# Token transposes joined into the attention drain, a first-layer weight quarter split over two homes, and a filler matmul left out

### What does this kernel compute?

```python
# attention: queries pooled in pairs, 4 batches x 8 heads, 1152 keys, head size 64
q_pool = q.reshape(B, H, S // 2, 2, D).mean(axis=3)
attn = softmax(scale * q_pool @ k^T);  x = (attn @ v) laid out as (2304 tokens, 512)
# soft mixture of experts: 8 experts, 4 slots each, hidden size 1024
logits = x @ phi                                   # 2304 x 32
slot_input = softmax(logits, over tokens).T @ x    # 32 x 512
h = relu(slot_input[e] @ w1[e]);  slot_out[e] = h @ w2[e]      # for each expert e
y = softmax(logits, over slots) @ slot_out
# gated unit: n = y / rms(y) * rms_g;  out = (silu(n @ w_gate) * (n @ w_val)) @ w_out
```

### What does the change do?

- Two token-transpose jobs move from period 6 of the drain to period 2, and one stays at period 6 (`drain(0)`, `drain(1)`). The first eight jobs get a new order, the logits of tile 0 follow right behind them, and the wait for the last attention output (`O1`) stands there. The transposes go round over five PSUM banks instead of six, and the jobs are shared between ScalarE and VectorE by a list.
- The second quarter of the second group's w1, one load of 2 MB that waited for the slot sums of two tiles, becomes two loads of 1 MB, each behind one tile's sums.
- The fourth quarter was one load of 2 MB behind the first quarter's use of group 0's weights. Two of its four experts now go to a new tile, `w1_fourth`, in the region of `x_nat`, behind the last slot sums (`z_ready` 2); the other two stay where and when they were.
- `build_spread`, which writes to that region too, moves on VectorE from the row shares to behind the second group's copies of `hid_t`.
- The matmul `keep_clock` (two passes of 128x512) after the transposes of `comb` is gone.

```diff
--- before.py
+++ after.py
@@ -655,7 +655,7 @@
         def pair(at):
             for t in range(NTILE):
                 if (at.pair, t) == (NPAIR, 6):
-                    drain()
+                    drain(1)
                 for j in range(3):
                     job(at, JOBS.index(("main", t, j)))
                     if at.pair < NPAIR:
@@ -666,6 +666,8 @@
                     if (t, j) in EXTRA:
                         job(at, JOBS.index((EXTRA[t, j], t, j)))
                     if j == 1:
+                        if (at.pair, t) == (NPAIR, 2):
+                            drain(0)
                         for back in (0, 1):
                             if t + NTILE * back in PV:
                                 weighted(at, back, *PV[t + NTILE * back])
@@ -999,22 +1001,31 @@
     hid_t = mem.sb("hid_t", [P, FC, P], FP32)
     st_plain = mem.sb("st_plain", [P, KT, NS], FP32)
     st_scaled = mem.sb("st_scaled", [P, KT, NS], FP32)
+    spread_at = mem.at
+    w1_fourth = mem.sb("w1_fourth", [P, 2, F1], FP32)
+    mem.at = spread_at
     spread = mem.sb("spread", [P, 2, 4, 4, NS], F32R)
     gram = mem.sb("gram", [P, P], FP32)
     comb_t = mem.sb("comb_t", [P, SQ], FP32)
     product = mem.sb("product", [P, NI, B, NS], FP32)
     eps = mem.sb("eps", [P, 1], FP32)
     one_col = mem.sb("one_col", [P, 1], FP32)
-    assert mem.at <= mem.x_end
+    assert spread_at + 4 * 2 * F1 <= mem.at - 64 and mem.at <= mem.x_end
     upper = mem.slots_of_four[:, :, :, :]
-    w1_next = [w1_first[:, :, :], w1_second[:, :, :], w1_third[:, :, :], upper[:, :, 0, :]]
+    w1_next = [w1_first[:, :, :], w1_second[:, :, :], w1_third[:, :, :], None]
+
+    def w1_next_of(c, r):
+        if c < KT - 1:
+            return w1_next[c][:, r, :]
+        return w1_fourth[:, r, :] if r < 2 else upper[:, r, 0, :]
+
     w2_next = [upper[:, :, n, :] for n in (1, 2, 3)] + [mem.slots[4][:, :].rearrange("p (r n) -> p r n", r=4)]
 
     x_tiles = x_nat[:, :, :].rearrange("p i (b c d) -> p b i c d", b=B, c=HP)
 
 
     banks = mem.banks
-    NTB = 6
+    NTB = 5
     lt_soon, lt_late = banks[:, 6, 0:P * len(SOON)], banks[:, 7, 0:SQ - P * len(SOON)]
     l_ps = banks[:, 4:6, :].rearrange("p a n -> p (a n)")[:, 0:NI * P]
     z_soon, z_late, s_ps = banks[:, 1], banks[:, 2], banks[:, 3]
@@ -1033,7 +1044,19 @@
     z_step = sem("z_step")
     z_ready, z_out, s_ready = sem("z_ready"), sem("z_out"), sem("s_ready")
 
-    xt_jobs = [[(b, i)] for i in range(NF) for b in range(B)] + [[(0, NF), (1, NF)], [(2, NF), (3, NF)]]
+    xt_jobs = [[(0, 0)], [(1, 0)], [(2, 0)], [(0, 1)], [(1, 1)], [(3, 0)], [(2, 1)], [(3, 1)]] + [
+        [(b, i)] for i in range(2, NF) for b in range(B)] + [[(0, NF), (1, NF)], [(2, NF), (3, NF)]]
+    XT_BY_ACT = (0, 1, 2, 5, 6, 8, 10, 12, 14, 16)
+
+    def xt_by_act(n):
+        return n in XT_BY_ACT
+
+    def xt_count(n):
+
+        return sum(xt_by_act(m) == xt_by_act(n) for m in range(n + 1))
+
+    def xt_copied(pe, n):
+        pe.wait_ge(xt_out_a if xt_by_act(n) else xt_out_v, xt_count(n))
 
     def rows_of(i):
         return P if i < NF else TAIL
@@ -1048,27 +1071,31 @@
         return xt[i % 2] if i < NF else xt_tail
 
     def jobs_of(i):
-        return range(B * i, B * i + B) if i < NF else range(B * NF, B * NF + 2)
+        return [n for n, job in enumerate(xt_jobs) if job[0][1] == i]
 
     def slots_sync(sp):
         for r, tile in ((0, NF - 2), (2, NF - 1), (1, NF)):
             sp.wait_ge(lt_step, tile + 1)
             sp.dma_start(w1_next[2][:, r, :], mem.w1_v[4 + r, :, 2, :]).then_inc(w1_in[2], 16)
-        sp.wait_ge(z_step, 1)
-        sp.dma_start(w1_next[1], mem.w1_v[4:8, :, 1, :].rearrange("e p f -> p e f")).then_inc(w1_in[1], 16)
+        for tile in range(2):
+            sp.wait_ge(z_step, tile + 1)
+            sp.dma_start(w1_next[1][:, 2 * tile:2 * tile + 2, :], mem.w1_v[4 + 2 * tile:6 + 2 * tile, :, 1, :].rearrange(
+                "e p f -> p e f")).then_inc(w1_in[1], 16)
+        sp.wait_ge(z_ready, 2)
+        sp.dma_start(w1_fourth[:], mem.w1_v[4:6, :, 3, :].rearrange("e p f -> p e f")).then_inc(w1_in[3], 16)
         sp.wait_ge(slots_done, 1)
         sp.dma_start(w1_next[2][:, 3, :], mem.w1_v[7, :, 2, :]).then_inc(w1_in[2], 16)
 
-    FIRST_JOBS = 2
+    FIRST_JOBS = (range(0, 2), range(2, 3))
 
     def token_transposes(pe, n):
         i = xt_jobs[n][0][1]
         rows = rows_of(i)
         if n >= NTB:
-            pe.wait_ge(xt_out_v if n % 2 else xt_out_a, (n - NTB) // 2 + 1)
-        elif n == B - 1:
+            xt_copied(pe, n - NTB)
+        if (B - 1, 0) in xt_jobs[n]:
             pe.wait_ge(att.out_by_dve, att.normalised("O0"))
-        elif n == NTB - 1:
+        elif (B - 1, NF) in xt_jobs[n]:
             pe.wait_ge(att.out_by_dve, att.normalised("O1"))
         for m, (b, _) in enumerate(xt_jobs[n]):
             for c in range(KT):
@@ -1077,8 +1104,8 @@
                                            ident[0:rows, 0:rows])
         last.then_inc(xt_ready, 1)
 
-    def drain_tensor(pe):
-        for n in range(FIRST_JOBS):
+    def drain_tensor(pe, part):
+        for n in FIRST_JOBS[part]:
             token_transposes(pe, n)
 
     def slots_tensor(pe):
@@ -1086,9 +1113,11 @@
         def logits(i):
             if i == 0:
                 pe.wait_ge(small_in, 32)
-            done = (jobs_of(i)[-1] + 1) // 2
-            pe.wait_ge(xt_out_a, done)
-            pe.wait_ge(xt_out_v, done)
+                pe.wait_ge(att.out_by_dve, att.normalised("O1"))
+            for by_act in (True, False):
+                mine = [n for n in jobs_of(i) if xt_by_act(n) == by_act]
+                if mine:
+                    xt_copied(pe, mine[-1])
             rows = rows_of(i)
             for c in range(KT):
                 for b in range(B):
@@ -1097,9 +1126,10 @@
                                             start=(c == 0), stop=(c == KT - 1), tile_position=(0, 32 * b))
             last.then_inc(lt_step, 1)
 
-        for n in range(FIRST_JOBS, B):
+        for n in range(FIRST_JOBS[1].stop, 2 * B):
             token_transposes(pe, n)
-        for i in range(1, NI):
+        logits(0)
+        for i in range(2, NI):
             for n in jobs_of(i):
                 token_transposes(pe, n)
             logits(i - 1)
@@ -1122,7 +1152,7 @@
         exp_transposes(SOON, 0)
         logits(NF)
         pe.wait_ge(e_out_a, 1)
-        slot_sums(0, z_soon)
+        slot_sums(0, z_soon).then_inc(z_step, 1)
         pe.wait_ge(peak_spread, 1)
         nc.tensor.matmul(top_ps, same_slot[:], peak_by[:, :, :].rearrange("p g b -> p (g b)"), start=True, stop=True
                          ).then_inc(top_ready, 1)
@@ -1166,7 +1196,7 @@
                     banks[:, n % NTB, 0:rows * KT * count].rearrange("p (b c t) -> p c b t", b=count, c=KT))
 
     def slots_scalar(act):
-        for n in range(0, len(xt_jobs), 2):
+        for n in XT_BY_ACT:
             xt_job_out(act, nc.scalar.copy, n).then_inc(xt_out_a, 1)
         act.wait_ge(peak_done, 1)
         nc.scalar.activation(exp_t[:, 0:P * len(SOON)], lt_soon, ACT.Exp, bias=minus_peak[:, 0:1],
@@ -1212,8 +1242,9 @@
                                     ALU.mult).then_inc(peak_done, 1)
             return nc.vector.tensor_scalar(peak_by[:, part, :], row_group[:], peak[:, part:part + 1], None, ALU.mult)
 
-        for n in range(1, B * NF, 2):
-            xt_job_out(dve, nc.vector.tensor_copy, n).then_inc(xt_out_v, 1)
+        for n in range(B * NF):
+            if not xt_by_act(n):
+                xt_job_out(dve, nc.vector.tensor_copy, n).then_inc(xt_out_v, 1)
         peak_of(0, lt_soon, len(SOON))
         xt_job_out(dve, nc.vector.tensor_copy, B * NF + 1).then_inc(xt_out_v, 1)
         peak_of(1, lt_late, NI).then_inc(peak_spread, 1)
@@ -1256,7 +1287,6 @@
         dve.wait_ge(row_step, 1)
         nc.vector.tensor_tensor(cflat, lflat, tok_a[:, :].unsqueeze(2).broadcast_to([P, NI * B, NS]),
                                 ALU.subtract).then_inc(row_shifted, 1)
-        build_spread(dve)
         dve.wait_ge(row_exp, 1)
         nc.vector.tensor_reduce(tok_a[:], cflat, axis=AX.X, op=ALU.add).then_inc(row_step, 1)
         dve.wait_ge(row_step, 2)
@@ -1434,7 +1464,7 @@
         val_v = w_val.rearrange("(c p) n -> c p n", p=P)
         wo_v = w_out.rearrange("(f p) n -> p f n", p=P)
         sp.wait_ge(w1_used, 1)
-        sp.dma_start(w1_next[3], mem.w1_v[4:8, :, 3, :].rearrange("e p f -> p e f")).then_inc(w1_in[3], 16)
+        sp.dma_start(upper[:, 2:4, 0, :], mem.w1_v[6:8, :, 3, :].rearrange("e p f -> p e f")).then_inc(w1_in[3], 16)
         for n in range(4):
 
             if n < 2:
@@ -1471,11 +1501,8 @@
 
     @block.tensor
     def _(pe):
-        att.tensor(pe, lambda: drain_tensor(pe))
+        att.tensor(pe, lambda part: drain_tensor(pe, part))
         slots_tensor(pe)
-
-        def keep_clock():
-            nc.tensor.matmul(banks[:, 2, :], ident[:], hid_t[:, 0:4, :].rearrange("p f q -> p (f q)"), start=True, stop=True)
 
```

(6 more changed lines are left out.)

### What did one profiled run look like?

The page is one execution under the profiler, slowest core; times in us unless marked ns, Lnnn a source line. Parts: engine busy times, 40 slices in busy tenths (PEclk is TensorE's granted clock), DMA queues, the critical chain, the costliest instruction groups (busy, mean ns, idle before and its releaser), DMA issues.

```text
span 789.9 us, 16123 instructions
## 1 busy us (share of the span) xinstructions
PE 776.1 (98%) x5247; PEld 581.4 (74%) x5247; DVE 469.4 (59%) x909; ACT 461.5 (58%) x875; POOL 187.6 (24%) x249
## 2 busy tenths in 40 slices
PE   8999999999999999999999999999998999999998
PEld 7777777787777777777777777767333888888886
DVE  5766667666676766766667666664514645454443
ACT  4776666776666767677676766663104644343433
POOL 5351422514225143151331512000000650000000
PEclk9999999999999999999999999999999999999999
DMA  8529856383463744637447344939999101010111
GB/s 223 137 68 264 234 130 136 87 197 84 125 149 78 191 90 120 157 77 184 93 116 166 76 117 101 347 111 367 316 411 408 66 1 54 0 54 7 48 42 39
DMA packets 77958, 112.01 MB, mean 142 GB/s; under 512 B 45408, under 2 KB 47456, under 8 KB 76384
## 3 DMA queue, kind: packets, MB, share of 16 engines
q1 hardware_dynamic: 77760, 111.24, 49.4%
q10 hardware_dynamic: 160, 0.26, 0.1%
HBM read 71.37 MB, written 4.72 MB: 96 GB/s over the span
## 4 chain that ended last, share of the span: by engine, by line
PE 94%; DMA 3%; DVE 1%; issue 1%; ACT 0%; SPq 0%; DVEq 0%; ACTq 0%
PE banks L521 24%; PE banks L584 21%; PE banks L617 20%; PE banks L1668 19%; DMA weights<-in_moe_w 2%; PE banks L1588 2%; PE banks L1592 2%; PE banks L1553 1%; PE banks L1076 1%; PE banks L1514 1%; DMA q_in<-in_q 1%; PE banks L1116 1%; PE banks L1095 1%; PE banks L651 1%; PE banks L1562 0%
## 5 line engine op out<-in xcount | busy, mean ns | idle before, releaser
L584 PE MATMUL banks<-k_stack,q_stack 128*128 128x384 f32 x960 | 275.8, 377 | 2.1 <-DVE q_stack L801 1.6
L772 ACT COPY pt<-banks 128x384 f32<-128x384 f32 x288 | 138.2, 480 | 152.7 <-PE banks L521 152.6
L521 PE MATMUL banks<-ident,probs 128*128 128x128 f32 x1296 | 219.5, 278 | 0.4 <-ACT probs L744 0.3
L521 PEld LDWEIGHTS banks<-ident,probs 128*128 128x128 f32 x1296 | 156.5, 140 | 67.8 <-issue 41.9
L744 ACT ACTIVATE probs<-banks,neg_max 128x1152 f32<-128x1152 f32 x144 | 175.9, 1222 | 7.4 <-DVE neg_max L841 3.0
L617 PE MATMUL banks<-pt,v_in 128*64 128x320 f32 (+1 forms) x1152 | 167.3, 417 | 0.9 <-ACT o_t L759 0.9
L584 PEld LDWEIGHTS banks<-k_stack,q_stack 128*128 128x128 f32 x960 | 148.3, 192 | 2.9 <-issue 2.0
L837 DVE TENSOR_REDUCE row_max<-banks 128x1 f32<-128x384 f32 x144 | 80.1, 556 | 117.0 <-PE banks L584 115.5
L830 DVE TENSOR_REDUCE row_max<-banks 128x1 f32<-128x768 f32 x144 | 136.6, 948 | 2.8 <-PE banks L584 2.2
L617 PEld LDWEIGHTS banks<-pt,v_in 128*64 128x64 f32 x1152 | 72.0, 136 | 58.1 <-issue 25.8
L353 POOL TENSOR_TENSOR k_hi<-k_lo,one 128x512 fp32r<-128x512 f32 (+1 forms) x45 | 37.2, 826 | 280.4 <-ACT k_lo L690 262.6
(11 more groups left out here) (196 smaller groups left out, 672.4 us busy)
## 6 DMA issues: line engine op xcount, KB each, us to landing
weights<-in_moe_w SPq DMA_DIRECT2D x7, 2048.0 KB, 11.6
v_in<-in_v SPq DMA_DIRECT2D x16, 576.0 KB, 4.0
k_in<-in_k SPq DMA_DIRECT2D x30, 288.0 KB, 4.9
k_stack<-k_hi SPq DMA_DIRECT2D x30, 288.0 KB, 3.6
k_stack<-k_lo SPq DMA_DIRECT2D x30, 288.0 KB, 3.4
q_in<-in_q SPq DMA_DIRECT2D x14, 512.0 KB, 5.2
slots_of_four<-in_moe_w SPq DMA_DIRECT2D x12, 512.0 KB, 12.8
q_stack<-q_hi SPq DMA_DIRECT2D x30, 144.0 KB, 3.3
```

The lines of the kernel that those rows point to most:

```text
L521: last = nc.tensor.transpose(tbank[:, bank, cols], src, ident[0:rows, 0:rows])
L584: last = nc.tensor.matmul(scores[:, bank, 0:CH], q_stack[at.par][:, h, order, cols], k_stack[at.par][:, h, keys], start=(x == 0), stop=(x ...
L772: nc.scalar.copy(pt_out(at, e), pt_from(at, e)).then_inc(out_by_act, 1)
```

### How long did it take before?

| | |
|---|---|
| median of three runs | 791.23 us (789.98 to 792.96) |
| the profiled execution: its own time | 791.8 us |
| its span in the profile | 789.9 us |
| TensorE matmul busy | 776.1 us (98%) |
| TensorE weight load busy | 581.4 us (74%) |
| VectorE busy | 469.4 us (59%) |
| ScalarE busy | 461.5 us (58%) |
| GpSimd busy | 187.6 us (24%) |
| chain that ended last | PE 94%, DMA 3%, DVE 1%, issue 1% |

### What was predicted before the run?

TensorE's program was taken to bound from attention's end to the first expert group, then the last w2 quarter's load at 593.47 us; 1.2 plus 0.87, about 2.1 us, off 791.2 gives 789.1 us, range 787.0 to 791.2.

### What happened to the run time?

New time over old: 0.9962, so close to no change.

| | before | after |
|---|---|---|
| median | 791.39 us (789.98 to 792.96, 6 runs) | 788.04 us (787.77 to 789.04, 6 runs) |
| ratio to before, 95% interval | | 0.9962 (0.9952 to 0.9972) |
| span of the profiled execution | 789.9 us | 787.1 us |
| TensorE matmul busy | 776.1 us | 775.2 us |
| TensorE instructions | 5247 | 5245 |

The kernel became 3.35 us faster by the medians, 3.0 us by the ratio. The spans of the two profiled executions differ by 2.8 us.

A forecast was written before the change was run, and what follows sets the result against it.

The forecast's parts named there:

- the transposes: In TensorE's drain, two moved jobs fill a 0.94 us hole and the new order removes most of a 0.31 us wait: 1.2 us.
- the loads' term: On the DMA side, the split and new home fill time when engines were not full: last w2 quarter lands 0.87 us earlier.
- the sentence on the filler: At 591.72 to 593.47 us the filler matmul stood in a 1.75 us wait, so leaving it out gives nothing by itself.
- two stretches of 1.5 us: DMA stretches whose unfilled shares, 0.27 and 0.31, were taken as the room for the loads, together 0.87 us.
- shrink to some 0.9 us: TensorE's 1.75 us wait for the last w2 quarter, ending at 593.47 us before, was to shrink to this size.
- the moved VectorE work: On VectorE, the moved work was claimed to fit into idle time; no size was given.
- The way to the other side: Without filler, TensorE idles about 1.7 us at 591 us, clock falls, matmuls slow: about 793 us; slower by over 0.5% 0.04.

### Why was the prediction right, and where it was not?

The forecast was 789.1 us, 2.1 us faster, for a measured 788.04 us, 3.35 us faster by the medians and 3.0 us by the ratio. Direction and range held. Of its two terms, the transposes came out near their size, the loads' term was half of what it should have been, and the sentence on the filler was wrong.

**The main cause** is the two changes to the loads of w1: the second quarter parted in two, and half of the fourth quarter sent to a place that comes free earlier. With both undone, and all else as in the changed kernel, it took 791.41 us against 788.04 us, and the ratio to the kernel before went from 0.9962 to 1.0006. Of these 3.5 us about 1.4 us are slow matmuls at half the clock, a price that only the kernel without the filler pays; with the filler kept the loads gave about 1.7 us by the ratios. The new place is the larger part: with only the new place undone the ratio to before was 1.0006, with only the parting undone 0.9977. They filled the DMA engines: in the 10 us from 25 to 35 us behind the start of the second value group these moved 415 GB/s in the changed kernel, 401 and 407 in two others that have both changes (one with the filler put back, one with the transposes undone), 355 and 377 in the two that have neither, and 319 in the kernel before. So the last quarter of w2 landed before TensorE asked for it. The wait in front of the last 16 matmuls of the experts, 1.75 us before with the filler matmul standing in it, was gone.

**The moved transposes: 1.2 us forecast, 1.10 us in the trace.** Two jobs were to fill TensorE's hole of 0.94 us in the drain, and the new order was to remove a wait of 0.31 us. Both came about as said: the first logits start at 541.74 us instead of 542.84. With the transposes alone put back, the stretch from the drain to the end was 1.1 us longer in the trace, and the kernel took 788.83 us, 0.8 us more. By the ratios of the timings it is 0.55 us.

**The loads: 0.87 us forecast, 1.7 us in the trace.** This is the term that was mis-sized. It took the unfilled DMA share of two stretches of 1.5 us, 0.27 and 0.31, as all that the new loads could fill. But the engines were not full over most of 20 us. Two of the stretches that it left out, in the kernel before (busy time of PE, PEld, DVE, ACT and POOL, granted clock, DMA share, GB/s):

```profile
554.00:555.50 1.50, 1.50 (x14) 0.59 (x13) 0.71 (x4) 0.32 (x3) 0.00 (x0) 1.00 0.74 221
555.50:557.00 1.50, 1.50 (x16) 0.68 (x18) 1.20 (x6) 0.02 (x1) 0.00 (x0) 1.00 0.85 298
```

From 554.0 to 570.5 us the mean share before was 0.90, which leaves 1.65 us. That is close to the 1.7 us by which the last quarter of w2 came earlier beyond the 1.1 us of the transposes, though with one trace on each side the closeness may be luck. In bytes the room looks larger: those 16.5 us ran at 312 GB/s where full stretches run at 410, which is 3.9 us of transfer, and under half of it was gained. So the step that failed is the choice of two stretches for the whole, and not the share as such.

**The wait would "shrink to some 0.9 us": it vanished.** This follows from the mis-sized term. The last 16 matmuls now start 0.87 us behind the start of the transposes of `comb`, back to back with them. The load landed at about 590.6 us, by its time of issue and its time to landing, so both arrived together.

**"Leaving the filler out gives nothing by itself": it gives about 1 us in the trace.** The forecast sentence holds only while there is a wait for the filler to stand in. With the filler put back alone, the stretch was 0.97 us longer, and the time 788.30 us against 788.04 (ratios 0.9970 and 0.9962, with overlapping intervals). So in the times it is 0.3 to 0.6 us.

**How the three add up.** By the ratios, step by step: the transposes alone (filler kept) 0.9992, with the loads 0.9970, without the filler 0.9962. That is 0.6, 1.7 and 0.6 us; the first has the moved VectorE work in it. The single steps rest on intervals of about 0.1% to each side; only the loads' step without the filler, 1.0006 to 0.9962, is clear of them by itself. In the traces the 2.78 us are shared otherwise: 1.10 us for the transposes, 0.70 us for the loads as long as the filler stands there (2.54 us from the transposes of `comb` to the last 16 matmuls before, 1.84 us with both loads changed and the filler kept), and 0.97 us for leaving the filler out. So of the 1.7 us that the load came earlier, TensorE could use more than 0.7 us only because the filler was gone.

**The way to the other side** was that TensorE, without the filler, would idle, its granted clock would fall, and the time would be 793 us. In the changed kernel it did not come about, since there was no idle time: the clock is 1.00 around 591 us. But the mechanism is real. With the loads put back and the filler left out, TensorE idled 2.20 us, the clock fell to 0.50, and 16 matmuls took 3.33 us instead of 1.92. Its price was 1.41 us and not the roughly 4 us between 789.1 and 793 us, because the clock was back at 1.00 before the next work. So it was the moved loads that made the filler needless: with the loads undone, the kernel without it had a ratio of 1.0006 to before and the one with it 0.9992, 1.1 us apart, with intervals that overlap a little. The mean granted clock was 0.998 or less in 8 of 11 runs without the filler and in 1 of 12 with it.

**The moved VectorE work** cost nothing that the trace shows: `build_spread` runs from 585.19 to 586.5 us in the new place, and the next VectorE work, the copy of `comb_t`, waits 4.18 us for TensorE behind it. No run put it back alone.

### What carries over to other kernels?

Add up the room for an earlier load over the whole time in which it can be in flight, and not over one or two stretches that look empty; the bytes per second against a full stretch of the same trace give an upper bound. When a wait may vanish, look again at everything that was free because it stood in the wait; when a wait stays, ask how long TensorE idles in it and what the clock does behind it. A change that only fills holes in the loads is worth most where the load's landing decides between no wait and a wait with a clock drop behind it.

### What did the runs show of the hardware?

- TensorE idle for 2.20 us and for 2.30 us: the granted clock behind it was 0.50. Idle for 1.60 us: it stayed at 1.00. In the kernel before, the filler left 0.63 us, and it stayed at 1.00. After the 2.20 us the clock fell only when the matmuls had run again for 0.4 us; in the case of 2.30 us it fell during the idle time. Every case is one execution.
- The last quarter's landing scatters from one execution to another by 1 us with the same loads (use at 59.82 and 58.72 us behind the start of the second value group with neither change to the loads; landing at about 57.5 and 56.8 us with both), and the kernels that wait for it scatter in time: 789.1 to 793.8 us in 12 runs with the fourth quarter undone, against 787.8 to 789.0 us in 6 runs of the changed kernel.
- Parting the second quarter without the fourth's new home did not help: the last quarter was used 60.86 us behind the start of the second value group, and 59.82 us with neither. Why it was later, or whether that is scatter, stays open.
